# Attention and two expert layers: setup by head, last products by query tile, first choice of expert summed early, first expert evicted before its splits

**Trace summary.** How to read it: one execution, slowest core, us unless ns; L and a number is a source line. 1 busy time by engine, 2 the same in 40 slices (tenths; PEclk the granted TensorE clock), 3 DMA queues, 4 the chain that set the end, 5 groups by cost and what they waited for, 6 DMA issues and landing times.

```text
span 876.8 us, 12893 instructions
## 1 busy us (share of the span) xinstructions
PE 809.7 (92%) x4715; PEld 650.5 (74%) x4715; DVE 503.0 (57%) x857; ACT 417.8 (48%) x683; POOL 252.0 (29%) x256
## 2 busy tenths in 40 slices
PE   4899999999998579999999838999999999999996
PEld 2556666666665569999999728879799897989795
DVE  4767777778777756666666265435164462536221
ACT  4667767778787445554554024234153351525110
POOL 2000000000002313333342206345455473546231
PEclk9799999999999789999999968999999999999999
DMA  5512422041002567667676505426264583445110
GB/s 179 187 73 78 167 95 80 23 163 26 15 13 76 194 238 240 238 217 234 219 234 205 191 22 151 177 84 218 74 240 139 185 245 115 129 164 167 50 38 36
DMA packets 50040, 123.18 MB, mean 140 GB/s; under 512 B 10449, under 2 KB 12497, under 8 KB 49712
## 3 DMA queue, kind: packets, MB, share of 16 engines
q1 hardware_dynamic: 35488, 87.21, 29.9%
q0 software_dynamic: 12032, 28.56, 9.9%
q10 hardware_dynamic: 2448, 6.46, 1.9%
HBM read 109.34 MB, written 17.92 MB: 145 GB/s over the span
## 4 chain that ended last, share of the span: by engine, by line
PE 84%; DVE 6%; DMA 4%; ACT 2%; issue 2%; POOL 1%; POOLq 0%; ACTq 0%; SPq 0%; DVEq 0%
PE ps L1257 27%; PE ps L1275 23%; PE ps L1084 9%; PE ps L1107 8%; PE ps L1093 7%; PE ps L1303 3%; PE ps L1229 2%; DMA raw<-in_moe_w 2%; PE ps L1074 2%; PE ps L1120 2%; DVE row_low L743 1%; DMA xm<-x_tokens,ids 1%; PE ps L1199 1%; ACT w_hi L609 1%; DMA x_sb<-x_tokens 1%
## 5 line engine op out<-in xcount | busy, mean ns | idle before, releaser
L609 ACT ACTIVATE w_hi<-raw 128x1024 fp32r<-128x1024 f32 x120 | 125.1, 1055 | 102.4 <-PE ps L1257 76.2
L944 DVE TENSOR_TENSOR w_lo<-raw,w_hi 128x1024 fp32r<-128x1024 f32 x120 | 145.3, 1225 | 43.6 <-ACT w_hi L609 43.2
L1275 PE MATMUL ps<-xTm_hi,w_hi 128*128 128x224 f32 (+1 forms) x512 | 156.4, 305 | 2.9 <-ACT xTm_hi L597 2.9
L1275 PE MATMUL ps<-xTm_hi,w_lo 128*128 128x224 f32 (+1 forms) x512 | 156.5, 306 | 0.0
L1275 PE MATMUL ps<-xTm_lo,w_hi 128*128 128x224 f32 (+1 forms) x512 | 156.3, 305 | 0.0
L1257 PE MATMUL ps<-w_hi,hT_hi 128*128 128x512 f32 x320 | 129.7, 405 | 5.7 <-DVE hT_lo L954 5.7
L1257 PE MATMUL ps<-w_hi,hT_lo 128*128 128x512 f32 x320 | 125.9, 393 | 0.0
L1257 PE MATMUL ps<-w_lo,hT_hi 128*128 128x512 f32 x320 | 125.7, 393 | 0.0
L743 DVE TENSOR_REDUCE row_low<-ps 128x1 f32<-128x768 f32 x96 | 91.7, 955 | 47.0 <-PE ps L1084 46.3
L1084 PEld LDWEIGHTS ps<-K,Q 128*128 128x128 f32 (+1 forms) x384 | 68.1, 198 | 63.7 <-issue 35.3
L486 ACT ACTIVATE probs<-ps,exp_in 128x768 f32<-128x768 f32 x96 | 95.2, 991 | 22.2 <-DVE exp_in L747 22.0
(11 more groups left out here) (219 smaller groups left out, 1087.3 us busy)
## 6 DMA issues: line engine op xcount, KB each, us to landing
raw<-in_moe_w SPq DMA_DIRECT2D x128, 512.0 KB, 4.7
rows_K<-in_k SPq DMA_DIRECT2D x8, 768.0 KB, 4.3
rows_Q<-in_q SPq DMA_DIRECT2D x8, 768.0 KB, 5.9
v<-in_v SPq DMA_DIRECT2D x8, 384.0 KB, 3.3
out<-xr ACTq DMA_DIRECT2D x1, 3072.0 KB, 14.7
x_tokens<-x_sb ACTq DMA_DIRECT2D x2, 1536.0 KB, 5.6
x_sb<-x_tokens SPq DMA_DIRECT2D x12, 256.0 KB, 5.1
K<-row_bits_K SPq DMA_DIRECT2D x24, 24.0 KB
```

The source lines that it names most:

```text
L609: a.activation(w_hi[E % 2][:, c, :], raw[:, c % RING, :], ACT.Copy).then_inc(split_hi, 1)
L944: v_.tensor_tensor(w_lo[E % 2][:, c, :], raw[:, c % RING, :], w_hi[E % 2][:, c, :].bitcast(f32), ALU.subtract).then_inc(split_lo, 1)
L1275: last = te.matmul(ps[:, n % UP_BANKS, j * TW + PAD:(j + 1) * TW], w_[par][:, kk, f], x_[:, kk, PAD:TW], start=(kk == 0 and m == 0), stop= ...
```

**Old kernel.**

| what | value |
|---|---|
| median of 3 runs | 873.44 us (871.44 to 875.84) |
| profiled execution: its own time, its span | 878.92 us, 876.8 us |
| PE busy, share of span | 809.7 us, 92% |
| PE busy in 0 to 18 us | 6.56 us |
| PE busy in 18 to 255 us | 230.91 of 237 us |
| PE busy and granted clock in 271 to 293 us (end of attention, placing) | 13.08 of 22 us, 0.85 |
| PE busy and granted clock in 293 to 333 us (gathers and first expert) | 32.23 of 40 us, 0.87 |
| PE busy and granted clock in 333 to 480 us (experts that follow) | 147.00 of 147 us, 1.00 |
| first score matmul starts | 14.99 us |

**Task.**

```python
q_bits = (np.einsum('bhsd,dk->bhsk', q, proj) > 0)      # k_bits likewise
mask = q_bucket[:, :, :, None] == k_bucket[:, :, None, :]
scores = np.where(mask, scale * np.matmul(q, k.transpose(0, 1, 3, 2)), -1e9)
attn = softmax(scores); x = attn @ v                    # x: 1536 x 512
# layer 1
logits = normed(x) @ normed(expert_emb).T / tau
expert_idx = np.argmax(logits, axis=1)
for e in range(8):
    h = np.maximum(x[mask] @ w1[e], 0.0)                # 512 -> 1024
    out[mask] = gate_w[mask, None] * (h @ w2[e])        # 1024 -> 512
# layer 2: noisy logits, the two best experts, the same two products
```

**Patch.** Four parts. (1) Setup: the first pair's rows are loaded by head, its bit rows are made and placed by head, GpSimd makes what they need first, and PE runs transposes of the identity before and after the first bit matmuls. For all pairs the bit rows are cut in four quarters of 384 columns instead of three thirds of 512. (2) The last half of the last pair multiplies by v one query tile at a time, into a score bank, two of the three tiles inside steps 10 and 11. (3) The logit shares of tiles 0 to 5 are summed and ranked in pair HP+1; those of tiles 6 to 11, but for the last three half-heads, are summed in step 9 of the last pair, and the rest is ranked between the two products of the last `weigh`. (4) In the first expert ACT and DVE evict a group of the hidden layer before they split the next expert's two chunks, not after.

```diff
-    GW = 4 * P
+    GW = 3 * P
...
+        LAST_OB, LAST_XB = SCORE
         PV_AT = {1: (0, 1), 2: (2,), 3: (3,), 4: (4,), 5: (5,)}
 
         def flat(t):
             return t[:].rearrange("p h s -> p (h s)")
 
-        def place_bits(eng, n, j, thirds=range(3)):
+        def bits_landed(n):
+            return 128 * (n + 1) - 48
+
+        def place_bits(eng, n, j, quarters=range(4), landed=bits_in):
             name = "KQ"[j]
-            eng.wait_ge(mask_done, 2 * n + j + 1)
-            for t in thirds:
+            if n == 0 and quarters[0] < 2:
+                eng.wait_ge(mask_first, j + 1)
+            else:
+                eng.wait_ge(mask_done, 2 * n + j + 1)
+            for t in quarters:
                 eng.dma_start(flat(opd[name + "2"][n % 2])[D:D + UP, t * GW:(t + 1) * GW].bitcast(f32),
-                              row_bits[name][32 * t:32 * t + UP, :]).then_inc(bits_in, 16)
+                              row_bits[name][32 * t:32 * t + UP, :]).then_inc(landed, 16)
...
-            load_rows(0)
-            place_bits(sp, 0, 0)
-            place_bits(sp, 0, 1, (2,))
-            sp.wait_ge(bits_in, 96)
+            for head, landed in enumerate((first_in, (k_in[0], q_in[0]))):
+                cols = slice(head * S, (head + 1) * S)
+                for j, (name, src) in enumerate((("K", kT), ("Q", qT))):
+                    sp.dma_start(rows_in[name][0][:, cols], src[0, 0, :, cols]).then_inc(landed[j], 16)
+            place_bits(sp, 0, 0, (0, 1), bits_first)
+            place_bits(sp, 0, 1, (1,))
+            place_bits(sp, 0, 0, (2, 3))
+            place_bits(sp, 0, 1, (3,))
+            sp.wait_ge(bits_first, 48)
+            sp.wait_ge(bits_in, bits_landed(0))
...
+            g.memset(proj_two[:], 0.0)
+            g.iota(lane_i[:], [[0, 1]], base=0, channel_multiplier=1).then_inc(k_first, 1)
+            g.memset(zeros[:], 0.0)
+            g.memset(ident[:], 0.0).then_inc(k_zero, 1)
+            pool.wait_ge(k_zero, 1)
+            g.affine_select(out=ident[:], in_=ident[:], compare_op=ALU.not_equal, fill=1.0, base=0,
+                            pattern=[[-1, P]], channel_multiplier=1).then_inc(k_first, 1)
...
-            act.wait_ge(k_ready, 1)
+            act.wait_ge(k_first, 2)
             a.activation(table[:, 1:2], zeros[0:1, 0:1], ACT.Exp).then_inc(act_table, 1)
-            for head in range(2):
-                q_high(0, head)
-                q_again(0, head)
-            place_bits(act, 0, 1, (0, 1))
+            q_high(0, 0)
+            q_again(0, 0)
+            place_bits(act, 0, 1, (0,), bits_first)
+            q_high(0, 1)
+            act.wait_ge(k_in[0], 16)
+            a.activation(opd["K1"][0][:, 1, :], rows_in["K"][0][:, S:2 * S], ACT.Copy).then_inc(k1_done, 1)
+            place_bits(act, 0, 1, (2,))
+            q_again(0, 1)
             exp_block(0, 0)
             exp_block(0, 1)
             for n in range(PAIRS):
                 main(n)
             evac_o(PAIRS - 1, 0)
             first_high(len(HIGH_AT))
-            for c in range(len(SQUARE_AT), HALF):
+            squares(QC + HALF, 0, DM - P, 0, 4 * (PAIRS - 1))
+            evac_o(PAIRS - 1, 1)
+            for c in range(1, HALF):
                 squares(QC + HALF + c, 0, DM - P, 0, 4 * (PAIRS - 1))
+            store_x(1, slice(0, HALF), 4 * PAIRS - 2)
             for c in range(HALF):
                 squares(QC + c, DM - P, DM, 1, 4 * PAIRS - 2, c * P)
-            evac_o(PAIRS - 1, 1)
+            first_high(NCH // 2)
+            store_x(1, slice(HALF, QC), 4 * PAIRS)
+            for c in range(HALF):
+                squares(QC + HALF + c, DM - P, DM, 1, 4 * PAIRS, c * P)
+            for c in range(NCH // 2 + 1, NCH):
+                first_high(c)
...
                     for i in range(KF // FC):
-                        split(E + 1, *range(FC * i, FC * (i + 1)))
+                        if E:
+                            split(E + 1, *range(FC * i, FC * (i + 1)))
                         n = KF // FC * e + i
                         act.wait_ge(s["up_ps"], n + 1)
                         a.activation(hT_hi[:, FC * i:FC * (i + 1), PAD:TW],
                                      ps[:, n % UP_BANKS, 0:FC * TW].rearrange("p (k n) -> p k n", n=TW)[:, :, PAD:],
                                      ACT.Relu).then_inc(s["up_hi"], 1)
+                        if E == 0:
+                            split(E + 1, *range(FC * i, FC * (i + 1)))
                     for h in range(MT):
                         if e + 1 < NX:
                             x_macro(e + 1, h)
...
+            def first_bit_rows(j, head):
+
+                dve.wait_ge(bits_ps if head else bits_first_ps, j + 1)
+                rows = slice(64 * head, 64 * head + 32 + UP)
+                v_.tensor_scalar(row_bits["KQ"[j]][rows, :], ps[rows, (OB, XB)[j], 0:GW], bit_floor[rows, 1 - j:2 - j],
+                                 MASK if j else 1.0, ALU.is_gt, ALU.mult).then_inc(mask_done if head else mask_first, 1)
...
+                if (n, hf) == (PAIRS - 1, 1):
+                    rank_last()
...
+            def first_max(i, mx, tiles, counted=None):
+
+                lnk = link
+                n = tiles.stop - tiles.start
+                oh, logits, tmp = r_oh[:, i, tiles], r_log[:, tiles], r_tmp[:, tiles]
+                mx, mv = mx[:, tiles], r_s[:, tiles]
+                bc = lambda x: x.unsqueeze(2).to_broadcast([P, n, NX])
+                down = iota_down[:].unsqueeze(1).to_broadcast([P, n, NX])
+                lnk(v_.tensor_reduce(mx, logits, AX.X, ALU.max))
+                lnk(v_.tensor_tensor(tmp, logits, bc(mx), ALU.is_equal))
+                lnk(v_.tensor_tensor(tmp, tmp, down, ALU.mult))
+                lnk(v_.tensor_reduce(mv, tmp, AX.X, ALU.max))
+                if counted is not None:
+                    v_.tensor_tensor(r_ohb[:, tiles], down, bc(mv), ALU.is_equal).then_inc(counted, 1)
+                lnk(v_.tensor_tensor(oh, down, bc(mv), ALU.is_equal))
...
+            def rank_last():
+                tile_sums(r_log[:, QC:NT], slice(QC, NT), slice(2 * HP - 3, 2 * HP), 4 * PAIRS - 1)
+                first_max(0, r_mx, slice(QC, NT), onehot_ready)
+
+            def tile_sums(out, tiles, parts, written):
+                dve.wait_ge(x_part, written)
+                link(v_.tensor_reduce(out, part_log[:, tiles].rearrange("p t k (h e) -> p t e (k h)", h=2)[:, :, :, parts],
+                                      AX.X, ALU.add))
...
+                    if n == HP + 1 and s == 8:
+                        tile_sums(r_log[:, 0:QC], slice(0, QC), slice(0, 2 * HP), 4 * HP)
+                    if n == HP + 1 and s == 10:
+                        first_max(0, r_mx, slice(0, QC), onehot_ready)
+                    if n == PAIRS - 1 and s == 9:
+                        tile_sums(r_log[:, QC:NT], slice(QC, NT), slice(0, 2 * HP - 2), 4 * n)
+                        link(v_.tensor_copy(part_log[:, QC:NT, HP - 2, NX:2 * NX], r_log[:, QC:NT]))
 
             k_high(0, 0)
-            k_high(0, 1)
-            bit_rows(0, 0)
+            first_bit_rows(0, 0)
+            first_bit_rows(1, 0)
             k_low(0, 0)
-            bit_rows(0, 1)
+            first_bit_rows(0, 1)
+            first_bit_rows(1, 1)
...
                     for i in range(KF // FC):
-                        split(E + 1, *range(FC * i, FC * (i + 1)))
+                        if E:
+                            split(E + 1, *range(FC * i, FC * (i + 1)))
                         n = KF // FC * e + i
                         dve.wait_ge(s["up_hi"], n + 1)
...
+                        if E == 0:
+                            split(E + 1, *range(FC * i, FC * (i + 1)))
                     for h in range(2):
                         if e + 1 < NX:
                             x_macro(e + 1, h)
...
-            def tile_logits(tiles, written):
-                dve.wait_ge(x_part, written)
-                link(v_.tensor_reduce(r_log[:, tiles], part_log[:, tiles].rearrange("p t k (h e) -> p t e (k h)", h=2),
-                                      AX.X, ALU.add))
-                first_max(0, r_mx, tiles)
-
             weigh(PAIRS - 1, 0)
-            tile_logits(slice(0, NT - HALF), 4 * PAIRS - 2)
             first_low(len(LOW_AT))
             weigh(PAIRS - 1, 1)
-            tile_logits(slice(NT - HALF, NT), 4 * PAIRS - 1)
-            publish_onehot(0)
+            place_tokens(0)
             dve.wait_ge(act_step, 3 * QC)
             v_.tensor_reduce(r_ssq[:], part_ssq[:], AX.X, ALU.add).then_inc(rx_sq, 1)
-            place_tokens(0)
...
             te = nc.tensor
-            pe.wait_ge(k_ready, 1)
+
+            def keep_clock(n):
+                for _ in range(n):
+                    te.transpose(ps[:, 0, 0:P], ident[:], ident[:])
+
+            pe.wait_ge(k_first, 2)
+            keep_clock(12)
             pe.wait_ge(proj_done, 4)
 
+            def quarter_bits(j, i, bank, quarters):
+                for t in quarters:
```

(107 more changed lines are left out.)

55 lines of the change are left out of this document (16 added, 39 removed).

**Forecast.** PE was taken to bound the kernel nearly everywhere, the change acting where PE waits and on one small PE group. Terms 2.8 + 2.2 + 3.5 + 6.5 = 15 us, from 873.4 to 858.5 us, range 852.5 to 866.

**Outcome.** New time over old: 0.9952, so close to no change.

Over 20 runs each, the changed kernel takes 869.72 us (866.45 to 872.23) against 874.0 us (870.02 to 878.05) for the kernel before: ratio 0.9952, 95% interval 0.9937 to 0.9966. That is 4.3 us faster, where 15 were forecast.

A forecast was written before the change was run, and what follows sets the result against it.

The forecast's parts named there:

- First expert: PE's 5.3 us wait for low hidden groups: evicted first, the last waits only for earlier chunks; 6.5 us gain, clock included.
- The clock in the first expert: Granted clock of 0.87 in the first expert, against 1.00 later, should partly recover with the stall: 1.2 us.
- Last products: End of attention: two thirds of the 4.04 us of products with v move into steps where PE waits: 3 us.
- Choice of expert: PE's 2.6 us wait: writing x and the larger sum leave it, x is written before the placing: 0.5 us net.
- its way to the other side: Quarters don't overlap, earlier ranking delays row minima some 3 us, first expert waits for weights: about 879 us; slower, chance 0.02.
- Setup: Before the first scores: one head's rows suffice to begin, first head placed near 11 us, second near 13.5; 2.8 us gain.
- Bit matmuls: Fourteen places on the chain: four column groups overlap, 384 columns instead of 512, about 0.2 us each; 2.2 us counted.

**Why the prediction was wrong.**

The forecast was 15 us faster, to 858.5 us (852.5 to 866); the changed kernel takes 869.72 us, 4.3 us faster. Faster was right; the size was not. The main cause: the new order in the first expert, forecast at 6.5 us of the 15, gave nothing. With this part of the change alone the kernel took 876.57 us against 874.5, ratio 1.0018 (1.0000 to 1.0036), and the changed kernel with only this part undone took 867.79 us.

**First expert, 6.5 us forecast, about 0 measured: the step that failed.** The forecast said that the last hidden group, evicted first, waits only for earlier chunks, so that PE runs through. In the changed kernel the group did come in time, but it was not the only thing behind the splits. The next expert's first 128 tokens are evicted after the last split, and PE needs their low part before it transposes the second 128 tokens, in the middle of this expert's last products. The 4.6 us wait became one of 3.4 us under another name, because both stood behind the split of the same weight chunk, the next expert's last (it landed at 309.65 us in the trace of the changed kernel). With the old order put back into the changed kernel, PE waited 3.2 us for hidden groups there: nothing was won.

Runs show the cause. With the tokens put ahead of the last splits as well, and nothing else of the change, the kernel takes 870.38 us, ratio 0.9956, and the second expert starts 31.4 us after the placing instead of 39.2, though ACT got the last chunk no earlier (25.55 us after the placing; 25.65 with the evictions first alone). With only half of each weight chunk loaded from the second expert on it starts after 31.9 us in the old order and 32.2 us in the new. So the stall took two things, a chunk that came late and work that PE needed behind its split; to remove either is enough, and evicting first only chose which consumer was to wait.

**The clock in the first expert, 1.2 us forecast: there to be had, but not collected.** The granted clock has two levels, 1.2 and 2.4 GHz (0.5 and 1.00), and it fell to the lower one during or after the long wait, in the changed kernel as before. The last 27 matmuls of this expert, all behind the wait, took 7.5 and 6.7 us in two traces of the kernel before and 7.2 and 8.4 us in two of the changed kernel. With the tokens ahead they took 6.2 us, at 1.00. So 1.0 and 2.2 us of the changed kernel's time here are clock, and their difference is more than half of the 2.0 us by which its two traces differ in this stage (35.8 and 37.8 us). With the old order put back into the changed kernel the waits came in three pieces, 2.1 us at most, the clock stayed at 1.00, the 27 matmuls took 6.2 us, and the stage took 35.0 us: shorter than with the evictions first.

Later experts also took longer: from the second expert to layer 2's placing 195.2 and 196.1 us in two traces of the changed kernel, 193.8 and 193.6 before. That part isn't explained, since the kernel without evictions first shows 196.1 too; with half loads it is 193.0.

**Last products, 3 us forecast, 0.7 us measured.** The forecast moved two thirds of the last 4.04 us into steps where PE waits. There was little waiting there. PE's timeline of the kernel before, from the last score at 270.77 us to the last return:

```profile
273.93 0.87 PE L1107 MATMUL ps<-probsT,v 128*64 128x384 f32 x4
275.19 0.85 PE L1093 MATMUL ps<-ident,probs 128*128 128x128 f32 x6 [0.39 <-ACT probsT L493]
275.96 0.87 PE L1107 MATMUL ps<-probsT,v 128*64 128x384 f32 x4
277.42 1.00 PE L1120 MATMUL ps<-back_w,o_sb 128*128 128x144 f32 x6 [0.59 <-ACT o_sb L498]
```

PE idled about 0.4 and 0.6 us here, and the last wait (0.59 us, for the last eviction) stays in either kernel. From the last row minimum to the last return it took 11.25 us before and 10.59 us after. The chain of waits names ACT for most of the time from 273.0 to 277.4 us, and yet PE was busy for 3.4 of these 4.4 us.

**Choice of expert, 0.5 us forecast, 0.5 us measured, but a cost left out.** The stretch from the last row minimum to the placing shortened by 1.2 us in all, 0.7 of them the products above. The ranking of the first tiles, put into an earlier pair in the steps where DVE prepares the next Q, costs 1.5 us there, of the 2.2 us that DVE works on it: 33.29 us between row minima twelve steps apart instead of 31.77. The forecast named this only in its way to the other side, and put it at nothing in its sum. Moved to the last pair it costs 0.3 us. A copy of 48 columns in the last pair's step 9 took 2.42 us beside a GpSimd iota; it cost only 0.4 us.

**Setup, 2.8 us forecast, 3.2 us measured** at the first row minimum (16.68 to 13.48 us); in the eight traces with this setup it starts between 13.24 and 14.22 us, so 2.5 to 3.4 us. The start of the second pair can't be used: in two traces of the kernel before it differs by 3.3 us, and so does the granted clock (0.79 and 0.95 from 17 to 50 us).

**Bit matmuls, 2.2 us forecast, 3.2 us measured** with the quarters alone, from the second pair's first row minimum to the last one, which holds twelve of the fourteen operands. In the setup the quarters alone cost 0.5 us (17.23 us to the first row minimum). Four column groups overlap, 0.78 us per operand instead of 0.99. The Trainium skill, "TensorE: Matmul & The Clock Gate", Why this matters for your kernels, states that small matmuls whose outputs lie at different groups of 32 partitions run concurrently, and gives 2.38 times for three of them. The trace agrees that they overlap; its ratio no run here shows.

Setup and quarters alone take 866.31 us, ratio 0.9901 (0.9871 to 0.9931), 8.7 us faster: no worse than the whole change, and by the medians better. Of this, 2.1 to 2.5 us lie in the first expert, which that kernel doesn't change: the last weight chunk happened to come 1.7 us or more earlier there, for a reason that no run shows. The stages of the whole change before the experts add up to about 3 + 3.2 + 1.2 - 1.5 = 6 us, of which two sets of runs show 4.3 and 5.6 us. The remainder, up to 1.7 us, is within what the stretch from the placing to layer 2's placing varies between two traces of one kernel (231.1 and 233.9 us). With the tokens ahead of the last splits, the copy done as a maximum, and the ranking moved to the last pair, the changed kernel takes 863.64 us, ratio 0.9873 (0.9847 to 0.9899).

**What to carry to other kernels.**

Where an in-order engine waits for a load, moving one item ahead of that wait helps only if every item that the bottleneck needs soon moves too: list what stands behind the wait in program order, and who consumes each. To halve the loads shows whether late data has a part in a stall; it doesn't clear the order, for here the order alone removed the same stall. Try both. Look at the granted clock behind a stall too: here 27 matmuls behind waits of 2.5 to 4.6 us took 0.5 to 2.4 us longer than at 1.00. And before work is moved into the "waits" of an engine, add up its idle time there from its own timeline: the last products were moved among steps with 1.6 us of idle time and gained 0.7 us, and 2.2 us of ranking put among full steps of VectorE cost 1.5 us.

**What the runs showed of the hardware.**

- A copy of 48 float32 columns from SBUF to SBUF took 2.42 us on VectorE while a GpSimd iota ran, and ended 0.03 us after it; as a maximum of the same operand with itself it took 0.21 us beside the same iota. The Trainium skill, "SBUF — State Buffer", Who interferes with whom, states that a copy can take both read ports, one of which is shared with GpSimd and locked for a whole instruction, and that tensor_tensor has no such mode. Both timelines agree.
- The same kernel, in two executions, had a granted clock of 0.79 and of 0.95 from 17 to 50 us, and of 0.90 and 1.00 in the first products of layer 2. The stages that hold these stretches make 4.7 of the 5.2 us between its traces, more than the 4.3 us that the whole change gave.
- In the first expert of the kernel before the granted clock was 0.57 from 322 to 328 us, just after TensorE's wait of 4.6 us; in a kernel without that wait, at the same point, it was 1.00. The same 27 matmuls behind the wait took 7.5 us and 6.2 us. Behind waits in three pieces, 2.1 us at most, the clock stayed at 1.00 and they took 6.2 us.
